# Opening of a fused attention and two-MLP kernel: order of the first loads, products of ones, and queries prepared in pieces

## What was changed

Four things are changed. VectorE sets the `ones` tile first, and TensorE multiplies it with itself seven times before its first weight piece. The first loads go out on the one queue, in the order of use, with w3's first tile in three parts, w_out in eight, and keys and queries apart; four weight pieces stand ahead of slot 0, two in slots 0 and 1 each, and 24 in slots 2 to 22. The high and low parts of a pair's queries are made in six pieces, each two slots ahead of its scores, where they were made a head at a time. The copies of the first two heads' keys into `kb` move from GpSimd to ScalarE.

```diff
+    Q_PIECES = ((0, 0, 256), (0, 256, 512), (0, 512, 640), (1, 512, 640), (1, 0, 256), (1, 256, 512))
+    Q_GROUP = (0, 1, 2, 2, 3, 4)
+    Q_LAST = (3, 6)
+    def q_pieces(s):
+        p, grp = divmod(s + 2, 5)
+        return [(p, i) for i, g in enumerate(Q_GROUP) if g == grp and p < PAIRS and not (p == 0 and i < 3)]
...
     def w34_pieces(s):
-        if s < 0:
-            return range(3)
-        return range(3 + s * 29 // B_SLOT, 3 + (s + 1) * 29 // B_SLOT) if s < B_SLOT else range(0)
+        def done(s):
+            return (0, 4, 6, 8)[s + 2] if s < 2 else 8 + (s - 1) * 24 // (B_SLOT - 2)
+        return range(done(s - 1), done(s)) if s < B_SLOT else range(0)
...
             first = w3T[0][:, :, :].rearrange("p f n -> p (f n)")
             sp.dma_start(first[:, 0:2 * P], w3t[0, :, 0:2 * P]).then_inc(w3_first, 16)
-            sp.dma_start(wout[:, 0, :], w_out[0:P, :]).then_inc(wout_first, 16)
-            sp.dma_start(wout[:, 1, :], w_out[P:2 * P, :]).then_inc(wout_in[0], 16)
-            sp.dma_start(first[:, 2 * P:FT * P], w3t[0, :, 2 * P:FT * P]).then_inc(w3_in[0], 16)
+            load_wout(0)
             load_wout(1)
+            sp.dma_start(first[:, 2 * P:4 * P], w3t[0, :, 2 * P:4 * P]).then_inc(w3_second, 16)
             load_wout(2)
-            load_qk(1)
+            load_wout(3)
+            sp.dma_start(first[:, 4 * P:FT * P], w3t[0, :, 4 * P:FT * P]).then_inc(w3_in[0], 16)
+            load_wout(4)
+            load_wout(5)
+            load_k(0)
+            load_q(0)
+            load_wout(6)
+            load_wout(7)
+            load_w3(1)
             load_v(0)
+            load_k(1)
+            load_q(1)
+            load_w3(2)
             sp.wait_ge(padded, 4)
...
-            load_wout(3)
-            load_w3(1)
...
             # GpSimd
             head_k(0)
             head_k_lo(0)
-            head_k(1)
             pair_v(0)
             for s in range(GROUPS):
                 p, grp = divmod(s, 5)
                 normalise(s)
+                if s == 0:
+                    head_k(1)
...
             # TensorE
+                pe.wait_ge(qb_ready, 6 * p + (1, 2, 4, 5, 6)[grp])
+                if s in (0, 2):
+                    pe.wait_ge(k_twice, s // 2 + 1)
...
+            pe.wait_ge(ones_set, 1)
+            for _ in range(7):
+                pe.matmul(ps[:, SC, 0:P], ones[:, :], ones[:, :], start=True, stop=True)
             for w in w34_pieces(-1):
                 w34_piece(w)
...
             # ScalarE
-            def head_q(h):
-                act.wait_ge(qk_in[h % 2], 16 * (h // 2 + 1))
-                if h >= 2:
-                    act.wait_ge(score_ps, free_after(h))
-                act.activation(qa[:, h % 2, 0:QW], qk_raw[:, h % 2, 0:QW], ACT.Copy, scale=-SCALE).then_inc(qa_ready, 1)
+            def q_piece(p, i):
+                side, c0, c1 = Q_PIECES[i]
+                act.wait_ge(q_in[side], 16 * (p + 1))
+                if p >= 1:
+                    act.wait_ge(score_ps, units_to(5 * (p - 1) + Q_GROUP[i]))
+                act.activation(qa[:, side, c0:c1], qk_raw[:, side, c0:c1], ACT.Copy, scale=-SCALE).then_inc(qa_ready, 1)
+            def k_copy(h):
+                act.wait_ge(k_in[h], 16)
+                act.activation(kb[0:64, h, :], qk_raw[0:64, h, QW:QW + S], ACT.Copy).then_inc(k_twice, 1)
...
-            act.dma_start(qk_raw[:, 0, :], qk[0]).then_inc(qk_in[0], 16)
...
-            head_q(0)
             act.wait_ge(padded, 1)
             for part in range(2):
                 act.wait_ge(parted, part + 1)
                 act.dma_start(kb[64 + part:65 + part, 0, :].bitcast(F32), ...
+            q_piece(0, 0)
+            k_copy(0)
+            for i in range(1, 3):
+                q_piece(0, i)
...
             # VectorE
+            dve.memset(ones[:, :], 1.0).then_inc(ones_set, 1)
             dve.memset(row_sum[:, 0:1], 1.0).then_inc(warm, 1)
...
-            head_q_lo(0)
             pad(1)
+            for i in range(3):
+                q_lo_piece(0, i)
```

More of the change, by code:

```diff
@@ L179, in fused_kernel @@
         padded, clipped = sem("padded"), sem("clipped")
-        warm = sem("warm")
+        warm, ones_set = sem("warm"), sem("ones_set")
         f_in, logged, summed, parted, cum_saved = (sem(n) for n in ("f_in", "logged", "summed", "parted", "cum_saved"))
         g_in = sem("g_in")
-        qk_in = [sem("qk_in_A"), sem("qk_in_B")]
+        q_in, k_in = [sem("q_in_A"), sem("q_in_B")], [sem("k_in_A"), sem("k_in_B")]
         v_in = sem("v_in")
@@ L195, in fused_kernel @@
         o_ps, o_copied, x_part, x_ready = sem("o_ps"), sem("o_copied"), sem("x_part"), sem("x_ready")
-        wout_first = sem("wout_first")
-        wout_in = [sem(f"wout_in{i}") for i in range(4)]
-        w3_first = sem("w3_first")
+        wout_in = [sem(f"wout_in{i}") for i in range(FT)]
+        w3_first, w3_second = sem("w3_first"), sem("w3_second")
         w3_in = [sem(f"w3_in{i}") for i in range(FT)]
@@ L261, in _, with load_q, load_k @@
         def _(sp):
-            def load_qk(h):
+            def load_q(h):
                 if h >= 2:
-                    sp.wait_ge(qb_ready, h - 1)
+                    sp.wait_ge(qb_ready, 6 * (h // 2 - 1) + Q_LAST[h % 2])
+                sp.dma_start(qk_raw[:, h % 2, 0:QW], qk[h, :, 0:QW]).then_inc(q_in[h % 2], 16)
+            def load_k(h):
+                if h >= 2:
                     sp.wait_ge(k_ready, h - 1)
-                sp.dma_start(qk_raw[:, h % 2, :], qk[h]).then_inc(qk_in[h % 2], 16)
+                if 2 <= h < 4:
+                    sp.wait_ge(k_twice, h - 1)
+                sp.dma_start(qk_raw[:, h % 2, QW:QW + S], qk[h, :, QW:QW + S]).then_inc(k_in[h % 2], 16)
             def load_v(p):
@@ L284, in load_w3, with load_wout @@
                 sp.dma_start(w3T[n][:, :, :].rearrange("p f n -> p (f n)"), w3t[n]).then_inc(w3_in[n], 16)
-            def load_wout(i):
-                sp.dma_start(wout[:, 2 * i:2 * i + 2, :],
-                             w_out[2 * i * P:(2 * i + 2) * P, :].rearrange("(i p) n -> p i n", p=P)).then_inc(wout_in[i], 16)
+            def load_wout(fb):
+                sp.dma_start(wout[:, fb, :], w_out[fb * P:(fb + 1) * P, :]).then_inc(wout_in[fb], 16)
             def load_w12(t):
@@ L318, in _ @@
                 if grp == 0 and p + 1 < PAIRS:
-                    load_qk(2 * p + 2)
+                    load_k(2 * p + 2)
                     load_v(p + 1)
-                if s < FT - 2:
-                    load_w3(s + 2)
+                if s < FT - 3:
+                    load_w3(s + 3)
                 if s == 2:
                     sp.dma_start(g_col[:, :], g).then_inc(g_in, 16)
+                if grp == 1 and p + 1 < PAIRS:
+                    load_q(2 * p + 2)
                 if s in (9, 10):
@@ L331, in _ @@
                 if grp == 2 and p + 1 < PAIRS:
-                    load_qk(2 * p + 3)
+                    load_k(2 * p + 3)
                 if grp == 3 and p + 1 < PAIRS:
@@ L335, in _ @@
                     copy_k(2 * p + 2)
+                    load_q(2 * p + 3)
                 if s in (12, 17, 22):
@@ L368, in head_k @@
                 raw = qk_raw[:, side, QW:QW + S]
-                pool.wait_ge(qk_in[side], 16 * (h // 2 + 1))
+                pool.wait_ge(k_in[side], 16 * (h // 2 + 1))
                 if h >= 2:
@@ L373, in head_k @@
                 pool.wait_ge(k_hi, h + 1)
-                if h < 2:
-                    pool.tensor_copy(kb[0:64, side, :], raw[0:64, :]).then_inc(k_twice, 1)
-                    pool.wait_ge(k_twice, h + 1)
             def head_k_lo(h, s=-1):
@@ L453, in _ @@
                 if s == 0:
-                    pool.memset(ones[:, :], 1.0).then_inc(consts, 1)
                     pool.memset(eps_col[:, :], 1e-6).then_inc(consts, 1)
@@ L470, in scores @@
                     pe.wait_ge(padded, 3 if s == 0 else 7)
+                pe.wait_ge(qb_ready, 6 * p + (1, 2, 4, 5, 6)[grp])
+                if s in (0, 2):
+                    pe.wait_ge(k_twice, s // 2 + 1)
                 if grp == 0:
-                    pe.wait_ge(qb_ready, a + 1)
                     pe.wait_ge(k_ready, a + 1)
@@ L477, in scores @@
                 if grp == 2:
-                    pe.wait_ge(qb_ready, b + 1)
                     pe.wait_ge(k_ready, b + 1)
@@ L552, in w34_piece @@
                         pe.wait_ge(w34_lo, n - 1)
-                if n == 0 and quarter == 1:
-                    pe.wait_ge(w3_in[0], 16)
+                if n == 0 and quarter in (1, 2):
+                    pe.wait_ge(w3_second if quarter == 1 else w3_in[0], 16)
                 for fb in range(2 * quarter, 2 * quarter + 2):
[L556 to L559, removed]
+                    if n == 0:
+                        pe.wait_ge(wout_in[fb], 16)
                     mm = pe.matmul(ps[:, Y + n % 2, :], w3T[n][:, fb, :], wout[:, fb, :],
@@ L828, in _ @@
                     pT_hi_part(s - 1)
-                if s == 0:
-                    head_q(1)
```

(15 more changed lines are left out.)

## The computation

```python
# attention: 4 x 8 heads, 576 positions, 64 wide, with a decay per key and position
scores = scale * q @ k.T                       # scale = 1/8
cum = cumsum(log(clip(f, 1e-4, 1)))
scores = where(causal, -1e9, scores + cum[..., :, None] - cum[..., None, :])
attn = exp(scores - max); attn /= sum(attn) + 1e-9
x = (attn @ v)  -> (2304 tokens, 512)
# first MLP (d_ff 1024)
x = ((x @ w1) * (x @ w2)) @ w3 @ w_out
# second MLP (d_ff 1536)
xn = x / sqrt(mean(x*x) + 1e-6) * g
out = (silu(xn @ w_gate) * (xn @ w_val)) @ w_out2
```

## The kernel as it stood

| | |
|---|---|
| median of the runs | 994.32 us |
| profiled execution: its time | 992.57 us |
| its span in the trace | 990.8 us |
| TensorE products busy | 978.1 us (99%) |
| weight load | 910.1 us (92%) |
| VectorE | 494.7 us (50%) |
| ScalarE | 418.3 us (42%) |
| GpSimd | 236.3 us (24%) |
| TensorE's share of the chain that ended last | 94% |
| products of L560 (w34) with idle time before them | 62.9 us busy, 6.4 us idle, released by the load of w_out |

### Profiler output for the unedited kernel

How to read it: one execution, slowest core, us unless ns; L and a number is a source line. 1 busy time by engine, 2 the same in 40 slices (tenths; PEclk the granted TensorE clock), 3 DMA queues, 4 the chain that set the end, 5 groups by cost and what they waited for, 6 DMA issues and landing times.

```text
span 990.8 us, 17131 instructions
## 1 busy us (share of the span) xinstructions
PE 978.1 (99%) x6378; PEld 910.1 (92%) x6378; DVE 494.7 (50%) x1260; ACT 418.3 (42%) x1017; POOL 236.3 (24%) x312
## 2 busy tenths in 40 slices
PE   7999999999999999999999999999999999999998
PEld 3666899999999999999999999999999999999997
DVE  6788877777777777535567532112112112112211
ACT  4677766566666666434335433113112113112111
POOL 7568665344344434163000000000000000000000
PEclk9999999999999999999999999999999999999999
DMA  8533412222222220031022201001001001001001
GB/s 321 174 141 107 159 50 78 77 77 76 78 71 77 77 78 13 2 97 32 2 71 101 85 1 33 1 1 33 0 0 32 0 0 32 0 0 32 0 0 32
DMA packets 26379, 55.47 MB, mean 56 GB/s; under 512 B 2637, under 2 KB 11981, under 8 KB 26313
## 3 DMA queue, kind: packets, MB, share of 16 engines
q1 hardware_dynamic: 26056, 53.91, 16.7%
q10 hardware_dynamic: 256, 0.70, 0.2%
HBM read 45.30 MB, written 4.87 MB: 51 GB/s over the span
## 4 chain that ended last, share of the span: by engine, by line
PE 94%; DVE 2%; POOL 1%; DMA 1%; issue 1%; ACT 1%; SPq 0%; POOLq 0%; DVEq 0%; ACTq 0%
PE ps L648 30%; PE ps L581 20%; PE ps L658 15%; PE ps L596 10%; PE ps L511 4%; PE ps L560 4%; PE ps L497 4%; PE ps L536 3%; PE ps L527 2%; PE ps L489 2%; PE ps L541 1%; DVE xs L960 1%; DMA wout<-w_out 0%; PE ps L614 0%; POOL wtile L410 0%
## 5 line engine op out<-in xcount | busy, mean ns | idle before, releaser
L648 PE MATMUL ps<-xc,wtile 128*128 128x384 f32 x1728 | 311.1, 336 | 0.0
L648 PEld LDWEIGHTS ps<-xc,wtile 128*128 128x128 f32 x1728 | 301.6, 188 | 5.1
L581 PE MATMUL ps<-xs,wtile 128*128 128x256 f32 x1728 | 226.7, 283 | 0.1
L581 PEld LDWEIGHTS ps<-xs,wtile 128*128 128x128 f32 x1728 | 213.5, 189 | 1.6 <-DVE xs L960 0.3
L1080 DVE TENSOR_TENSOR prod_c<-ps,prod_c 128x384 f32<-128x384 f32 x72 | 40.2, 558 | 293.2 <-PE ps L648 293.2
L658 PE MATMUL ps<-wod,uc 128*128 128x512 f32 x648 | 160.6, 393 | 0.0
L658 PEld LDWEIGHTS ps<-wod,uc 128*128 128x128 f32 x648 | 120.5, 188 | 23.6 <-DVE uc L1083 1.3
L405 POOL TENSOR_SCALAR probs<-probs,row_inv 128x128 f32<-128x128 f32 (+2 forms) x144 | 81.4, 577 | 189.8 <-DVE row_inv L917 189.5
L596 PE MATMUL ps<-us,w 128*128 128x256 f32 x864 | 115.8, 283 | 0.9 <-DVE us L1014 0.9
L699 ACT ACTIVATE probs<-probs,row_min 128x128 f32<-128x128 f32 (+2 forms) x144 | 83.9, 583 | 67.8 <-DVE row_min L907 66.7
L851 ACT ACTIVATE prod_c<-ps 128x384 f32<-128x384 f32 x72 | 35.4, 492 | 180.4 <-PE ps L648 180.4
(11 more groups left out here) (82 smaller groups left out, 1033.0 us busy)
## 6 DMA issues: line engine op xcount, KB each, us to landing
qk_raw<-qk SPq DMA_DIRECT2D x31, 608.0 KB, 3.9
w_raw<-w_gv SPq DMA_DIRECT2D x12, 512.0 KB, 3.2
v_raw<-v_l SPq DMA_DIRECT2D x16, 320.0 KB, 4.3
out<-act_T SPq DMA_DIRECT2D x18, 256.0 KB, 2.7
kb<-ka SPq DMA_DIRECT2D x30, 144.0 KB, 2.3
w_raw<-w SPq DMA_DIRECT2D x8, 512.0 KB, 5.4
w3T<-w3t SPq DMA_DIRECT2D x7, 512.0 KB, 6.0
wo_raw<-wo SPq DMA_DIRECT2D x12, 256.0 KB, 2.7
```

Of the source, the lines that this page charges most:

```text
L581: mm = pe.matmul(ps[:, up_bank(n), j * CB:(j + 1) * CB], up_w(t, a, j, kt), xs[:, c % 2, b, kt, :], start=(kt == 0 and x == 0), stop=(kt = ...
L648: mm = pe.matmul(ps[:, slot + j, 0:CC], up_w(t, a, j, kt), xc[:, b, kt, :], start=(kt == 0 and x == 0), stop=(kt == KT - 1 and x == 2))
```

## A guess before measuring

The prediction took TensorE to bound the kernel from 16.6 us on. A gain of 4.5 us in the opening, less 0.6 us given back in slots 2 to 22, led to a forecast of 990.4 us, range 988.7 to 993.3.

## Timing with the edit

The edit hardly moved the run time (+0.21%).

The changed kernel takes 995.34 us (median of 18, 994.77 to 996.31) where the kernel before took 993.73 us (median of 18, 992.36 to 995.37): a ratio of 1.0021, 95% interval 1.0015 to 1.0027. It is slower by 1.6 us, where 990.4 us was forecast. All 18 runs of the changed kernel have a mean granted TensorE clock of 0.999 or 1.0, while of 41 runs of the old kernel with the clock on record six are at 0.998 and took 994.23 to 995.30 us, where the other 35 took 992.04 to 993.39 us. The profiled execution has a span of 993.5 us.

What follows compares the result with a forecast made beforehand.

Steps and rivals of the forecast that it cites:

- TensorE is the limit from 16.6 us on, so earlier TensorE work brings the end forward: From 16.6 to 120 us TensorE shows practically no idle time, so doing its work earlier shortens the kernel.
- The opening gains 4.5 us: Before slot 1's weight piece: start 1.1 us earlier than 17.94 us, two more 1.72 us pieces done; 4.5 us gained.
- The products of ones cost nothing: In the opening, TensorE's products of ones run before data arrives and cost nothing.
- Given back: 0.6 us: Slots 2 to 22: three filler pieces fewer, six query pieces add fixed cost on ScalarE and VectorE; 0.6 us lost.
- VectorE becomes the limit of slots 2 to 22: Slots 2 to 22: less filler makes VectorE the limit, query pieces stall each pair 0.4 us; about 996.5 us; chance 0.08.

## Afterwards

### Why the prediction was wrong

**The main cause.** The change moves three weight pieces (three times 1.72 us of TensorE) out of slots 2 to 22 and into the opening, and there they were free already. With three pieces left out of those slots of the old kernel, and nothing else changed, it took 993.31 us against 992.78 us, ratio 1.0006 (0.9996 to 1.0015): no gain for 5.2 us less work. With three pieces done twice it took 4.3 us longer, 1.0043 (1.0026 to 1.0059). So the slots are near a balance. Their filler about fills the time that the way of the scores through VectorE (bias, minimum, inverse, low parts), ScalarE (exponential) and GpSimd (normalisation) takes anyway. Leaving pieces out also changed the order in two of the three slots, which may hide some of a gain, up to 1.4 us in the traces (below), far from the 5.2 us. Emptier slots are not shorter slots, and a fuller opening delays the start: slot 2 begins 2.4 us later in the changed kernel (22.12 against 19.74 us). The second cause is the query pieces, which lengthen the very chain that then sets the pace: with queries by head, and all else of the change kept, the kernel took 993.88 us, 1.5 us less.

**"TensorE is the limit from 16.6 us on, so earlier TensorE work brings the end forward": wrong, and the step that decided.** By it the forecast counted two pieces done earlier, 2 x 1.72 us, as gained at the end. The runs show that they are not. It was read from TensorE's near absence of idle time (89.47 busy of 90 us between 22 and 112 us). An engine without idle time need not be the only limit: another chain of the same length waits behind it and shows as no one's idle time. The chain of waits of the old kernel gave a warning that was not used: between 68.6 and 88.6 us it ran through VectorE, ScalarE and GpSimd, though TensorE showed as busy there too.

**"The opening gains 4.5 us": too much, but not what decided.** The last rows of w_out landed at 12.19 us, not near 11. The first 10 us carried (170 + 340) x 5 = 2.55 MB, against (209 + 396) x 5 = 3.03 MB in the old kernel's profiled execution, and the loads that the prediction adds up come to 3.32 MB (0.52 + 2.10 + 0.07 + 0.62) rather than 3.24. Slot 1's first weight piece began 0.98 us later with two more pieces done, a gain of 2.5 us. The stage behind it gives nothing for it: with queries made a head at a time and the new opening kept, the kernel was not faster than the old one but 1.0011 (1.0001 to 1.0020).

**What the prediction did not have: TensorE's clock in the opening.** The old kernel's first weight products, of 512 columns, last 1.06 to 1.19 us each up to 11 us and 0.59 us from 11.5 us on; in the changed kernel they last 0.59 to 0.70 us from 6.2 us on. This is a reason why three old pieces filled the time from 5.50 to 13.24 us. The clock column shows 1.00 there; that the clock was low is read from the length, which after this first stretch is seen only where the column shows less than 1. And the old opening can lose the full clock again. The first two lines are of the kernel with three pieces left out, the third is of the old kernel (busy time by stretch; the granted clock is the third number from the end):

```profile
16.00:18.00 2.00, 2.00 (x5) 0.86 (x3) 0.74 (x1) 0.00 (x0) 1.92 (x4) 0.58 1.00 390
18.00:20.00 2.00, 2.00 (x6) 1.52 (x5) 0.63 (x3) 0.29 (x1) 1.17 (x3) 0.56 0.87 308
16.00:18.00 2.00, 2.00 (x8) 1.29 (x7) 1.55 (x6) 0.00 (x0) 1.59 (x4) 1.00 0.95 364
```

A granted clock of 0.58 over 2 us is a mean of the full 2.4 GHz and the lower level of 1.2 GHz; the product records of 512 columns in it last 1.06 us again. Ahead of it TensorE had sat idle for 1.75 us, until 15.47 us, for the last rows of w_out. This execution reached slot 2 at 21.70 us, and the one with three pieces done twice, whose clock also fell, at 21.59 us, where the old kernel at full clock reached it at 19.74 us with the same opening code. The 18 runs of the changed kernel show no such loss in their mean clock (0.999 or 1.0), nor do the ten with queries by head: a gain of the new opening, though not in the time that was forecast.

**"The products of ones cost nothing": held, as far as the trace shows.** They run from 1.06 to about 4.4 us, and the first weight piece starts at 4.46 us, where it started at 5.50 us. They may be what brings the weight products to full pace earlier (from about 6 us, where the old kernel's reach it at about 11), but they were not tried alone. They do not keep it: with the products of ones and the new loads, but the old spread of the filler, six of seven runs had a mean granted clock of 0.997 or 0.998.

**"Given back: 0.6 us": too small.** In the changed kernel the six query pieces cost 1.5 us (995.34 against 993.88 us with queries by head). On the old opening and filler the kernel took 2.9 us longer with them, 1.0029 (1.0020 to 1.0039), of which a later opening and a lower clock in four of the ten runs are a part. The estimate had only a fixed cost per operation. In the trace of the changed kernel VectorE's 26 query operations between 22 and 112 us last 19.8 us (13.6 and 6.2), those of the old kernel 10.2 us in 8. At the shortest durations seen it would be little: the shortest in the changed kernel takes 275 ns, the longest 1,665. VectorE, then GpSimd, in the changed kernel at 82 us (start, length, instruction):

```profile
81.79 1.67 DVE L921 SCALAR_TENSOR_TENSOR qb<-qk_raw,qa 64x128 fp32r<-64x128 f32 x2
83.39 0.54 DVE L941 CUSTOM_DVE_ANT_1 probs<-ps,masks 128x384 f32<-128x384 f32 x1
...
81.71 1.41 POOL L408 TENSOR_TENSOR ka<-qk_raw,ka 64x576 fp32r<-64x576 f32 x1
```

Two query operations of 128 columns need 1.67 us while GpSimd subtracts key parts from 81.71 to 83.12 us, and the bias and minimum of the next scores stand behind them until 83.39 us. ScalarE's exponential waited 24.3 us for the minima between 22 and 112 us, where it had waited 15.2 us. The Trainium skill, SBUF — State Buffer, section "Who interferes with whom", states that a VectorE instruction with two SBUF inputs contends with a GpSimd instruction that reads SBUF, over a shared pair of ports that is an exclusive lock. The trace agrees at this place: the query pair, which can be done in 2 x 0.275 us, ends 0.34 us after GpSimd's subtraction (83.46 against 83.12 us).

**The rival, "VectorE becomes the limit of slots 2 to 22": right in its mechanism, wrong in its reach.** It was priced as a stall of every pair, about 996.5 us. The measured loss arises in slots 2 to 23, not in all 16 pairs. From slot 34 on, the changed kernel runs at the old one's pace in every slot, a constant 2.83 us behind in the traces, where the first MLP is the filler: TensorE is busy for 287.1 of the 288 us from 112 to 400 us in it, so another chain costs nothing there. The chance of 0.08 given to it was too low.

**The sum.** The two medians differ by 1.6 us (995.34 against 993.73 us). Against the old kernel at full clock the change costs more. Of the 18 runs behind the 993.73 us eight took 994.06 us or longer, as those at the lower clock do, though their clock is not on record; the other ten have a median of 992.94 us, 2.4 us under the changed kernel. About 1.0 us of that is there without the query pieces (993.88 against 992.83 us for the old kernel's runs at full clock beside it), and about 1.5 us is theirs (995.34 against 993.88 us). With the old spread of the filler restored and all else of the change kept, the pieces put back lengthened slots 2 to 24 by 0.7 us in the traces, where their work is 5.2 us.

**What stays open.** How the price of the query pieces divides between VectorE and ScalarE is not settled. The new opening with queries by head passes slots 2 to 24 in 91.67 us and the old kernel with three pieces less in 94.02 us, though both hold 24 pieces there. 0.92 us of that is the later start of the first: both reach slot 16 at 79.8 us and slot 19 at 92.10 us, so here a delay of slot 2 is absorbed on the way. The other 1.4 us arise behind slot 19, where the weight piece stands before the transposes in one kernel and behind them in the other. That place was not varied by itself, so the part of the result that comes from the order within a slot, and not from the number of pieces, is not known.

### What to carry to other kernels

An engine with 99% busy time may be level with a second chain. Before moving its work out of a stage, leave the same amount out there and time it: no gain means that the work was filler. Before comparing the openings of two profiled executions, compare their granted clock stretch by stretch. Filler belongs in stages whose own chain is longer than the engine's necessary work, and small operations put on that chain are paid there and hidden elsewhere.

### What was not expected of the hardware

Operations of one shape on VectorE differ by a factor of more than two within one stage: the query subtraction of a whole head (64x640) took 806 to 2,006 ns in the old kernel between 22 and 112 us. The longest query operations of that stretch, above 1.4 us, in the old kernel and the changed one, all ran beside a GpSimd instruction that had begun up to 0.6 us before them. In two of three profiled executions of the same opening code the granted clock fell between 14 and 20 us, and slot 2 began 1.9 and 2.0 us later than in the third: close to half of the 4.5 us that the opening was to gain.
